# Loads of attention step 4 and the first weight piece issued ahead of a wait on the DMA queue, with more unused words behind the constants

**Profiler page.** The page is one execution under the profiler, slowest core; times in us unless marked ns, Lnnn a source line. Parts: engine busy times, 40 slices in busy tenths (PEclk is TensorE's granted clock), DMA queues, the critical chain, the costliest instruction groups (busy, mean ns, idle before and its releaser), DMA issues.

```text
span 631.0 us, 10044 instructions
## 1 busy us (share of the span) xinstructions
PE 619.6 (98%) x3751; PEld 530.3 (84%) x3751; DVE 216.3 (34%) x392; ACT 164.1 (26%) x356; POOL 198.4 (31%) x200
## 2 busy tenths in 40 slices
PE   8999999998999999999999999999999999999997
PEld 5787678886888888888989989898989899898987
DVE  7577534237222422234312132222313122322212
ACT  6688423223221322232111111111111111111111
POOL 7697799488000000018600058100186000000000
PEclk9899999998999999999999999999999999999999
DMA  7797133033000000002300013000022000001011
GB/s 210 215 255 178 47 100 100 22 88 94 3 1 0 1 0 0 0 1 87 97 0 0 0 50 101 33 0 0 0 87 62 0 0 0 0 0 42 0 42 42
DMA packets 19897, 30.88 MB, mean 49 GB/s; under 512 B 3457, under 2 KB 12737, under 8 KB 19873
## 3 DMA queue, kind: packets, MB, share of 16 engines
q1 hardware_dynamic: 19840, 30.51, 17.1%
q10 hardware_dynamic: 32, 0.05, 0.0%
HBM read 28.43 MB, written 1.97 MB: 48 GB/s over the span
## 4 chain that ended last, share of the span: by engine, by line
PE 94%; DVE 2%; POOL 1%; DMA 1%; issue 1%; SPq 1%; ACT 1%; DVEq 0%; POOLq 0%; ACTq 0%
PE bank L645 48%; PE bank L744 9%; PE bank L743 9%; PE bank L742 9%; PE bank L691 4%; PE bank L685 4%; PE bank L688 3%; PE bank L500 2%; PE bank L549 2%; PE bank L488 1%; DMA qk_s<-qk 1%; PE bank L579 1%; PE bank L533 1%; PE bank L471 1%; PE bank L633 1%
## 5 line engine op out<-in xcount | busy, mean ns | idle before, releaser
L645 PE MATMUL bank<-xx,wab 128*128 (+1 forms) x960 | 236.6, 398 | 0.0
L645 PEld LDWEIGHTS bank<-xx,wab 128*128 128x128 f32 x960 | 180.3, 189 | 41.6 <-issue 0.2
L1055 DVE SCALAR_TENSOR_TENSOR act_l<-bank,act_h 128x512 fp32r<-128x512 f32 x96 | 66.3, 692 | 237.5 <-ACT act_h L869 237.4
L869 ACT ACTIVATE act_h<-bank 128x512 fp32r<-128x512 f32 x96 | 57.4, 598 | 283.2 <-PE bank L744 216.7
L328 POOL TENSOR_TENSOR wab<-raw,zeros 128x768 fp32r<-128x768 f32 (+2 forms) x32 | 41.1, 1283 | 194.7 <-PE bank L691 125.9
L645 PE MATMUL bank<-xx,ex 128*128 x384 | 92.6, 391 | 0.0
L645 PEld LDWEIGHTS bank<-xx,ex 128*128 128x128 f32 x384 | 70.9, 188 | 13.4
L1015 DVE TENSOR_TENSOR prod<-prod,bank 128x512 f32<-128x512 f32 x36 | 24.7, 686 | 107.7 <-PE bank L645 107.6
L744 PE MATMUL bank<-ex,act_l 128*128 128x320 f32 x192 | 59.3, 309 | 0.0
L744 PE MATMUL bank<-wab,act_l 128*128 128x320 f32 x192 | 59.3, 309 | 0.0
L742 PE MATMUL bank<-wab,act_h 128*128 128x320 f32 x192 | 59.3, 309 | 0.0
(11 more groups left out here) (128 smaller groups left out, 635.5 us busy)
## 6 DMA issues: line engine op xcount, KB each, us to landing
raw<-w SPq DMA_DIRECT2D x16, 320.0 KB, 2.9
raw<-w SPq DMA_DIRECT2D x16, 256.0 KB, 2.5
nat_s<-nat SPq DMA_DIRECT2D x12, 324.0 KB, 7.9
qk_s<-qk SPq DMA_DIRECT2D x24, 160.0 KB
raw<-w SPq DMA_DIRECT2D x16, 128.0 KB, 2.7
tok<-o_gate SPq DMA_DIRECT2D x6, 320.0 KB, 7.7
raw<-w_out SPq DMA_DIRECT2D x6, 320.0 KB, 3.0
raw<-w_a SPq DMA_DIRECT2D x4, 384.0 KB, 3.7
```

Source lines behind the costliest of these rows:

```text
L645: last = nc.tensor.matmul(psum, a, b, start=start and i == 0, stop=stop and i == len(passes) - 1)
L869: nc.scalar.activation(act_h[:, f % 2, :], bank[f % 4][:, :], ACT.Relu).then_inc(hh_ready, 1)
L1055: nc.vector.scalar_tensor_tensor(act_l[:, f % 2, :], bank[f % 4][:, :], 0.0, act_h[:, f % 2, :].bitcast(F32), ALU.max, ALU.subtract).then_ ...
```

**Timings so far.**

| what | value |
|---|---|
| median of three runs | 631.85 us (631.56 to 631.92) |
| the profiled execution, its own time | 632.77 us |
| its span in the profile | 631.0 us, mean granted clock 0.995 |
| TensorE busy | 619.6 us, 98% |
| VectorE, ScalarE, GpSimd busy | 216.3, 164.1, 198.4 us |
| `MATMUL bank<-xx,wab` 128x512, 960 of them (L645) | 236.6 us, mean 398 ns |
| `MATMUL bank<-xx,ex` 128x512, 384 of them (L645) | 92.6 us, mean 391 ns |
| TensorE waiting for the DMA of `qk_s` | 1.1 us, once |
| TensorE waiting for GpSimd's `wout` | 1.6 us, once |
| queue waiting for `l_parts` (L285) | 4.9 us, until 17.1 us |
| queue issues weight pieces 0 and 1 | 19.16 us |
| queue issues the queries of step 4 (L258) | 20.26 us, the issue takes 1.68 us |
| DMA rate from 10 to 15 us | 282 GB/s |

**Reference program.**

```python
for t in range(S):
    m_new = np.maximum(f_gate[:, :, t] + m, i_gate[:, :, t])
    f_stab = np.exp(f_gate[:, :, t] + m - m_new)
    i_stab = np.exp(i_gate[:, :, t] - m_new)
    m = m_new
    C = f_stab[..., None, None] * C + i_stab[..., None, None] * np.einsum('bhd,bhe->bhde', vt, kt)
    n = f_stab[..., None] * n + i_stab[..., None] * kt
    y[:, :, t] = sigmoid(o_gate[:, :, t]) * (C @ qt) / max(|n . qt|, 1)
...
x = ((x @ w_a) * (x @ w_b)) @ w_out
...
for e in range(E):
    out += p[:, e:e + 1] * (np.maximum(x @ w1[e], 0.0) @ w2[e])
```

**Modification.** The first weight piece and the queries, keys and values of step 4 are issued ahead of the waits for `cum_clear` and `late_parts`. The output gates of chunk 2 (steps 4 and 5) are issued right behind the late sums, ahead of weight piece 1, and the loop of loads begins at step 5. The unused tensor behind the constants has 40 words in each partition in place of 11, which moves all buffers allocated behind it.

```diff
-        sb("pad", [P, 11], F32)
+        sb("pad", [P, 40], F32)
...
             load_output_gates(1)
+            load_mlp_piece(0)
+            load_queries(4)
+            load_values(4)
             sp.wait_ge(cum_clear, 1)
             sp.wait_ge(late_parts, 1)
             for part in range(3):
                 sp.dma_start(cum3[32 * part:32 * part + 2 * H, EARLY:NC], l_parts[:, part]).then_inc(late_cum_in, 16)
-            load_mlp_piece(0)
+            load_output_gates(2)
             load_mlp_piece(1)
             piece = 2
-            for n in range(4, STEPS):
+            for n in range(5, STEPS):
                 load_queries(n)
                 load_values(n)
                 if n % 2 == 0:
```

**After the run.** New time over old: 0.9898, so faster.

The changed kernel took 624.45 us (median of seven, 622.64 to 627.22) against 631.56 us (628.97 to 635.78) for the kernel before; the ratio is 0.9898, with an interval of 0.9861 to 0.9934. It is about 1% faster. The profiled execution took 622.64 us, with a span of 620.9 us against 631.0. The runs of the kernel before lie up to 6.8 us apart and those of the changed one 4.6 us, and the two profiled executions are 10.1 us apart where the medians differ by 7.1; what follows takes places and paces from the profiles, and gains from the ratios.

What follows compares the result with a forecast made beforehand. TensorE was taken to set the pace in the attention stage, with one late load costing 2.89 us; 631.85 - 2.9 = 628.95, taken as 629.1 us for a small new wait, range 628.2 to 630.9.

Steps and rivals of the forecast that it cites:

- the sum: Whole kernel: 631.85 - 2.9 = 628.95 us, taken as 629.1, allowing for a small new wait.
- the loads: Attention stage, step 4: transfers issued earlier should be in by about 20 to 21 us, before they are read; gain 2.89 us.
- 1 ns on 1,344 passes: Passes of 128x512 at 391 to 398 ns: the unused words move later buffers; 1 ns each is 1.3 us, either direction.
- the idle 1.15 us: TensorE waiting for the queries and keys of step 4; if only this goes, the gain is 1.15 us (630.7).
- the low clock behind it: Attention stage, matmuls after the wait for step 4: granted clock of 0.70; with the idle time, 2.89 us lost.
- The feared wait for the late sums: Attention, step 2's exponents: sums queue behind new bytes until about 27 us, wait 3.5 us, about 633.3 us; slower 0.07.

**Why the prediction was too cautious by more than half.**

The kernel went from 631.56 to 624.45 us. The measured ratio is 0.9898, some 6.4 us of 632, where 2.9 us were forecast and 628.2 us was the lowest time held likely.

- **The main cause** is the move of the buffers by 96 bytes, which the 40 unused words bring in place of 11. With the 40 unused words alone, in the old order of loads, the kernel took 623.7 us, a ratio of 0.9878 (0.9812 to 0.9944), and passes of 128x512 went from 234 to 227 ns. It moved `xx`, whose columns TensorE streams, to a whole multiple of 4096 bytes from `wab`, whose weights it loads meanwhile, and `act_h` and `act_l` to one from `wout`; before, all were 96 bytes short of that. Moving all buffers by 96 bytes together changed nothing (16 passes in 3.75 us in the kernel before, 3.63 us in the changed one, with or without that shift); moving `ex0` alone against `xx` slowed the passes on `ex0` from 1.84 to 1.88 us for eight. The MLP has 576 up and 288 down passes, 864 in all; at 7 ns each that is 6.0 us, and the trace has 5.6 us between the start of the MLP's down passes and the experts. The 384 expert passes on `wab` gain 0.20 us in 32, or 2.4 us, and the trace has 2.1 us.
- **The step that failed** is the sum: it took the loads alone and left the unused words at zero. In its place the runs showed some 7 ns less a pass, 7.7 us over the MLP and the experts (5.6 and 2.1 us). The prediction did say that they move every later buffer and that 1 ns on 1,344 passes is 1.3 us in either direction, but it gave that as a spread: its lowest time, 0.9 us under its forecast, allows for less than 1 ns a pass. The count also left out the MLP's 288 down passes, which have the same shape and gained too. The trace before held the hint. The passes on `wab` had a mean of 398 ns and those on `ex0` 391 ns, with the same shape, data type and streamed buffer `xx`; in the chain 32 of them took 7.48 and 7.26 us. The gap of 7 ns between twins was there to be asked about.
- **The loads: right in mechanism, the size only for one kind of execution.** The forecast was that the queries of step 4 would be there in time, and that the idle 1.15 us and the low clock behind it would go, 2.89 us in all. The wait did go: with the new order from step 3 to step 4 pass 4.83 us, as from step 4 to step 5 (4.84). With the order alone the kernel took 629.87 us, ratio 0.9953 (0.9927 to 0.9978), or 3.0 us less, and its MLP started 2.83 us earlier. But with the new order and 24 unused words, whose passes are slow too, the ratio was 0.9984 (0.9953 to 1.0016), and the words alone are no slower than both parts together (0.9878 with 0.9812 to 0.9944, against 0.9898 with 0.9861 to 0.9934). In the traces the MLP's first down pass comes at 76.35 us with the order alone and at 77.80 us with the words alone, which had the wait without a low clock: 1.45 us. So the order is worth 1.4 to 2.8 us in the traces, by whether the low clock falls behind the wait, and that the time of the order alone met the forecast is in part luck.
- **The low clock is only partly tied to the wait.** The forecast took the granted clock of 0.70 from 26 to 29 us as the result of the wait. With the words alone, TensorE waited 1.8 us for the same queries and the clock stayed at 1.00 up to 36 us; with the full change it had 0.66 from 12 to 16 us, after an idle 1.27 us near 9.7 us, and step 3 began 0.59 us late. The order is not the cause of that early stretch: the kernel before with all buffers moved by 96 bytes, in the old order, has 0.67 from 12 to 16 us as well. Why an execution has it in one place or the other stays open.
- **The feared wait for the late sums was nearer than forecast.** The forecast had the three transfers of `cum` stand behind the new bytes with some 2 us to spare. They took a median of 4.7 us to land in place of 2.0, and the spare time was gone. In the changed kernel TensorE doesn't wait for them; in the run with `act_h` and `act_l` moved by 32 bytes the last one, issued at 18.41 us, landed 5.48 us later, and TensorE waited 0.2 us.

**What to carry to other kernels.**

When a buffer's size or place changes, compare the pace of the same matmul with different buffers in the trace before: twins of one shape with unequal means (398 and 391 ns here) show what placement is worth. Where long matmuls bound the kernel, try the buffers that TensorE streams at a whole multiple of 4096 bytes from those whose weights it loads meanwhile (where, as here, the parts within the buffers lie at multiples of 512 bytes, the next multiple of 512 should do); that was worth 1% here for a few unused words. A change of order and a change of placement should be timed apart, since their sum hides which one paid.

**What the runs showed of the hardware.**

The pace of 128x512 passes (fp32r, one weight load of 128x128 for each) against the distance from `wab` to `xx`, as it stands to the nearest multiple of 4096 bytes (118784 in the first row):

| distance | 16 passes | one |
|---|---|---|
| 0 | 3.63 us | 227 ns |
| 64 bytes short | 3.73 us | 233 ns |
| 96 bytes short | 3.75 us | 234 ns |
| 128 bytes short | 3.71 us | 232 ns |

For the down passes a distance of 32 bytes more was enough (3 passes in 0.70 us and not 0.68). The passes of 128x320 showed nothing of it, 309 ns mean in both kernels.

The 4096 bytes are those of the buffers' starts and are more than a pass needs. Within `wab` the weights of one group of passes lie 512 bytes behind those of the group before and the rows of one weight matrix 6144 bytes apart; the parts of `xx` lie 2048 bytes apart. So counted from a multiple of 4096 the distances of single passes take every multiple of 512 bytes, and in the changed kernel the groups of 16 passes in the second and third MLP block all ran at 227 ns a pass. A distance that is a multiple of 512 bytes is enough here, then. Neither 256 nor other distances than these were tried.

The longer passes are not all alike. With a distance 64, 96 or 128 bytes short the starts in the trace lie 228 to 241 ns apart in a pattern that repeats (231 and 236 in turn at 64 bytes short). At a whole multiple the first five or so of a group can differ in the same way (231, 236, 228, 232, 231 in the experts), and then they stay at 226 to 227.

That weights are loaded while the pass before them streams can be seen in the records (188 ns a load beside a pass every 227 ns); that the two reads get in each other's way is an inference from the distance alone and is not shown. The Trainium skill, in TensorE: Matmul & The Clock Gate, section Step-by-step: what each phase is for, says that loading the next tile's weights doesn't steal SBUF read bandwidth from the running matmul. The runs here are in line with it at most at the distances of the first row; at the others the pass was 5 to 7 ns longer, and the measurement decides, whatever the cause of the longer pass.
